# Attention and two gated MLPs on one core: weight loads, roots, row scalings and first products moved in the order, K^T copied by ACT

## What was changed

The raw weights are loaded one slot at a time behind pieces of pairs 4 to 7. The roots and reciprocals of blocks 1 and 2 are taken in steps 1 and 2 and in the steps from 2 on of phase 0, into columns of `x_t` that are free by then. Their row scalings move into the down product of phase 0, two for each f. The pieces of block 0 start behind pair 7, six places apart. The first P1, P5 and P2 stand 12, 8 and 5 places ahead of the end of the attention. ACT copies K^T (Q with b = 1). The banks and some tiles of the MLP change places.

```diff
-            scale = [("R", last, h, 0) ...] + [("RV", last, h, c) ...]
-            scale += [("XN", t, h, c) for t in (1, last) for h, c in HALF_ROWS]
         for j in range(FT):
...
+            if ph == 0 and j in (1, 2):
+                for h in range(2):
+                    yield "R", j, h, 0
...
-            if ph == 0 and j:
-                yield from scale[3 * j - 3:3 * j]
+            if ph == 0 and j > 1:
+                for n in range(4 * RV_PARTS * (j - 2) // (FT - 2), 4 * RV_PARTS * (j - 1) // (FT - 2)):
+                    yield "RV", 1 + n // (2 * RV_PARTS), n // RV_PARTS % 2, n % RV_PARTS
...
+        scale = normed_rows(1) + normed_rows(2) if ph == 0 else []
         for f in range(FT - LAST_F):
...
+            yield from scale[2 * f:2 * f + 2]
...
+    RAW_RING, LW_PAIR = 4, 4
+    NORM_APART = 6
+    AHEAD = (("P1", 12), ("P5", 8), ("P2", 5))
-    order.insert(30, ("LW", 0, 0, 0))
+    for n in range(RAW_RING):
+        order.insert(order.index(("S", LW_PAIR + n, FULL - 1, 0)) + 1, ("LW", n, 0, 0))
...
-    among(BATCH_PAIRS - 1, 16, 8, scaled((0, 0)))
-    first = [("XW", 0, n, 0) for n in range(8)] + [... WA, WS, WB ...]
-    among(2 * BATCH_PAIRS - 1, 16, 8, scaled((0, 1), (1, 0)) + normed_rows(0))
-    among(3 * BATCH_PAIRS - 1, 16, 7, scaled((1, 1)) + first)
+    first = [("RV2", 0, h, c) for h in range(2) for c in range(RV_PARTS)] + normed_rows(0)
+    first += [("XW", 0, n, 0) for n in range(8)] + [... WA, WS, WB ...]
+    among(2 * BATCH_PAIRS - 1, 16, 1, [("R2", 0, h, 0) for h in range(2)])
+    among(2 * BATCH_PAIRS - 1, 22, NORM_APART, first)
+    mlp = [x for t in ... for m in ... for x in phase_order(t * MLPS + m)]
+    for x, behind in AHEAD:
+        mlp.remove((x, 0, 0, 0))
+        order.insert(len(order) - behind, (x, 0, 0, 0))
+    order += mlp
...
-    ring_by = ["ACT" if x[0] in ("T", "R2") else "DVE" for x in ring_use]
+    ring_by = ["ACT" if x[0] in ("T", "R2") or x[0] == "Q" and x[2] == 1 else "DVE" for x in ring_use]
...
-    a_ring, b_bank, c_ring, spare = (4, 6, 0), 5, (7, 1), (2, 3)
+    a_ring, b_bank, c_ring, spare = (4, 0, 6), 5, (1, 7), (2, 3)
...
+        def rms(t, h):
+            return x_t[:, (t - 1) * 2 + h, 0:W] if t else tok_cols(sq_sum, t, h)
...
-                elif kind == "LW":
-                    for k in range(RAW_RING):
-                        load_raw(k)
+                elif kind == "LW":
+                    load_raw(a)
...
# DVE
-                if kind == "Q":
+                if kind == "Q" and b != 1:
# ACT
+                if kind == "Q" and b == 1:
+                    n = ring_use[kind, a, b, c]
+                    if a >= 2:
+                        act.wait_ge(s_ready, unit(a - 2, 0) + 1)
+                    act.wait_ge(ring_ready, n + 1)
+                    apart(act)
+                    for src, dst in plain_copies(a, b, ring_bank[n]):
+                        nc.scalar.activation(dst, src, ACT.Copy).then_inc(act_taken, 1)
# wo_hi of ACT, for n == 0
-                    act.wait_ge(xn_done, TOKENS // W * KT)
-                    act.wait_ge(sq_added, PAIRS)
+                    act.wait_ge(ss_ready, rms_no(2, 1))
# PE, ahead of a pair's scores
+                        ring_taken(pe, ring_use["Q", a, 1, 0])
```

More of the change, by code:

```diff
@@ L128, in step_order @@
             yield "WB", ph, 1, 0
-            last = len(BLOCK_HALVES) - 1
-            scale = [("R", last, h, 0) for h in range(2)] + [("RV", last, h, c) for h in range(2) for c in range(RV_PARTS)]
-            scale += [("XN", t, h, c) for t in (1, last) for h, c in HALF_ROWS]
         for j in range(FT):
@@ L161, in step_order, with normed_rows @@
             yield "P3", ph, j, 0
-            if ph == 0 and j:
-                yield from scale[3 * j - 3:3 * j]
+            if ph == 0 and j > 1:
+                for n in range(4 * RV_PARTS * (j - 2) // (FT - 2), 4 * RV_PARTS * (j - 1) // (FT - 2)):
+                    yield "RV", 1 + n // (2 * RV_PARTS), n // RV_PARTS % 2, n % RV_PARTS
         yield "E2", ph, FT - 1, 0
+    def normed_rows(t):
+        return [("XN", t, h, c) for h, c in HALF_ROWS]
     def phase_order(ph):
@@ L201, in among @@
             at += apart
[L203 to L207, removed]
-    among(BATCH_PAIRS - 1, 16, 8, scaled((0, 0)))
-    first = [("XW", 0, n, 0) for n in range(8)] + [(x, 0, n, 0) for x, n in (("WA", 0), ("WS", 0), ("WB", 0), ("WA", 1), ("WS", 1))]
-    among(2 * BATCH_PAIRS - 1, 16, 8, scaled((0, 1), (1, 0)) + normed_rows(0))
-    among(3 * BATCH_PAIRS - 1, 16, 7, scaled((1, 1)) + first)
-    for t in range(len(BLOCK_HALVES)):
-        for m in range(MLPS):
-            order += phase_order(t * MLPS + m)
+    first = [("RV2", 0, h, c) for h in range(2) for c in range(RV_PARTS)] + normed_rows(0)
+    first += [("XW", 0, n, 0) for n in range(8)] + [(x, 0, n, 0) for x, n in (("WA", 0), ("WS", 0), ("WB", 0), ("WA", 1), ("WS", 1))]
+    among(2 * BATCH_PAIRS - 1, 16, 1, [("R2", 0, h, 0) for h in range(2)])
+    among(2 * BATCH_PAIRS - 1, 22, NORM_APART, first)
+    mlp = [x for t in range(len(BLOCK_HALVES)) for m in range(MLPS) for x in phase_order(t * MLPS + m)]
+    for x, behind in AHEAD:
+        mlp.remove((x, 0, 0, 0))
+        order.insert(len(order) - behind, (x, 0, 0, 0))
+    order += mlp
     S_RINGS = ((4, 5), (0, 1))
@@ L267, in attention_moe_program @@
     raw_use = {x: n for n, x in enumerate(raw_order)}
-    RAW_RING = 4
     raw_places = [n % RAW_RING for n in range(len(raw_order))]
@@ L295, in product_bank, with rms_no @@
         return b_bank if kind == "P2" else c_ring[j % 2] if kind in ("P5", "P3") else a_ring[j % 3]
+    def rms_no(t, h):
+        return (t - 1) * 2 + h + 1
     def rms_bank(h):
@@ L351, in attention_moe_program @@
             wo_sp = [sb(two, f"wo_sp{i}", [P, 2, DM], F32R) for i in range(WO_RING)]
-            th = [sb(two, f"th{i}", [P, W]) for i in range(2)]
-            p1 = sb(two, "p1", [P, W])
+            gate1, p1, th0 = (sb(two, x, [P, W]) for x in ("gate1", "p1", "th0"))
+            u2_0 = sb(two, "u2_0", [P, W])
             u2_gate2_val2 = sb(two, "u2_gate2_val2", [P, 3 * W])
-            u2 = [sb(two, "u2_0", [P, W])[:, :], u2_gate2_val2[:, 0:W]]
+            u2 = [u2_0[:, :], u2_gate2_val2[:, 0:W]]
             gate2, val2 = u2_gate2_val2[:, W:2 * W], u2_gate2_val2[:, 2 * W:3 * W]
@@ L359, in attention_moe_program @@
             u3 = sb(two, "u3", [P, W])
-            gate1 = sb(two, "gate1", [P, W])
+            th = [th0, sb(two, "th1", [P, W])]
             u_sp2 = [sb(two, f"u_sp2_{i}", [P, 2, 2 * W], F32R) for i in range(U_RING)]
@@ L570, in first_use @@
                 if bank in (rms_bank(0), rms_bank(1)):
-                    eng.wait_ge(rms_done, 2)
+                    eng.wait_ge(rms_done, rms_no(2, 1))
             elif bank == BANKS[before][0][2]:
@@ L895, in _ @@
                     w = W // RV_PARTS
-                    x = tok_cols(sq_sum, a, b)[:, c * w:(c + 1) * w]
+                    x = rms(a, b)[:, c * w:(c + 1) * w]
                     if kind == "RV2":
@@ L899, in _ @@
                     else:
-                        dve.wait_ge(rms_done, b + 1)
+                        dve.wait_ge(rms_done, rms_no(a, b))
                     nc.vector.reciprocal(x, x).then_inc(rinv_done, 1)
@@ L907, in _ @@
                     x = tok_cols(x_t[:, c, :], a, b)
-                    nc.vector.scalar_tensor_tensor(out=x, in0=x, scalar=g_col[:, c:c + 1], in1=tok_cols(sq_sum, a, b),
+                    nc.vector.scalar_tensor_tensor(out=x, in0=x, scalar=g_col[:, c:c + 1], in1=rms(a, b),
                                                    op0=ALU.mult, op1=ALU.mult).then_inc(xn_done, 1)
@@ L962, in _ @@
                         dve.wait_ge(si1_done, n)
-                    else:
-                        dve.wait_ge(ring_done, RINGS)
                     apart(dve)
@@ L1054, in _ @@
             for kind, a, b, c in order:
-                if kind == "T":
+                if kind == "Q" and b == 1:
[6 more added lines that the diff above has]
+                        nc.scalar.activation(dst, src, ACT.Copy).then_inc(act_taken, 1)
+                elif kind == "T":
                     n = ring_use[kind, a, b, c]
@@ L1069, in _ @@
                 elif kind == "R":
-                    act.wait_ge(ss_ready, b + 1)
-                    nc.scalar.activation(tok_cols(sq_sum, a, b), psum[:, rms_bank(b), 0:W], ACT.Sqrt, bias=eps_col[:, :],
+                    act.wait_ge(ss_ready, rms_no(a, b))
+                    act.wait_ge(blocks_done, len(SPLITS[0]))
+                    apart(act)
+                    nc.scalar.activation(rms(a, b), psum[:, rms_bank(b), 0:W], ACT.Sqrt, bias=eps_col[:, :],
                                          scale=1.0 / DM).then_inc(rms_done, 1)
@@ L1123, in _ @@
                         act.wait_ge(gate1_done, n)
-                    else:
-                        act.wait_ge(ring_done, RINGS)
                     act.wait_ge(p_ready[kind], n + 1)
@@ L1275, in _ @@
```

(5 more changed lines are left out.)

## What the kernel has to compute

```python
cum = np.cumsum(np.maximum(s, 0.0), axis=-1)
bias = -(cum[:, :, :, None] - cum[:, :, None, :])
scores = np.where(causal, -1e9, scores + np.minimum(bias, 0.0))
attn = softmax(scores)                       # sum + 1e-9
x = (attn @ v) -> [2304, 512]
xn = x / np.sqrt(np.mean(x * x, axis=-1, keepdims=True) + 1e-6) * rms_g
g = xn @ w_gate; silu = g / (1 + exp(-g))    # w_gate, w_val: 512 x 1536
x = (silu * (xn @ w_val)) @ w_out            # w_out: 1536 x 512
# and once more with w2_gate, w2_val, w2_out, without the norm
```

## Baseline

| what | value |
|---|---|
| time, median of 3 | 1102.88 us |
| the profiled execution's own time | 1104.51 us |
| its span | 1102.7 us |
| busy: PE, DVE, ACT, POOL | 95%, 71%, 56%, 66% |
| mean granted TensorE clock | 0.986 |
| PE busy, 0 to 50 us | 33.40 us |
| DVE busy, 180 to 190 us and 210 to 230 us | 8.91 of 10 us, 19.34 of 20 us |
| first product of the MLP | 252.8 us |
| down product of phase 0 begins | 356.11 us |
| first product of phase 1 | 406.06 us |

### Profiler output for the unedited kernel

How to read it: one execution, slowest core, us unless ns; L and a number is a source line. 1 busy time by engine, 2 the same in 40 slices (tenths; PEclk the granted TensorE clock), 3 DMA queues, 4 the chain that set the end, 5 groups by cost and what they waited for, 6 DMA issues and landing times.

```text
span 1102.7 us, 19046 instructions
## 1 busy us (share of the span) xinstructions
PE 1042.4 (95%) x5884; PEld 924.9 (84%) x5884; DVE 777.8 (71%) x1441; ACT 613.1 (56%) x1322; POOL 723.7 (66%) x830
## 2 busy tenths in 40 slices
PE   7699988879989999999999999999999999999998
PEld 3465655547888999997799999999879999999987
DVE  6567668875899457878578754888857776488752
ACT  4477776864645445555356553565545564365633
POOL 3477757688775927869468783687845868358731
PEclk9899989989999999999999999999999999999999
DMA  7655534301212311232312231122241223212111
GB/s 153 175 141 129 139 106 119 97 13 39 78 58 78 96 39 42 75 92 72 124 40 77 77 96 58 39 77 73 82 134 39 76 63 96 73 39 72 64 58 58
DMA packets 153618, 89.71 MB, mean 81 GB/s; under 512 B 62190, under 2 KB 135918, under 8 KB 153518
## 3 DMA queue, kind: packets, MB, share of 16 engines
q1 hardware_dynamic: 148718, 87.30, 27.7%
q10 hardware_dynamic: 4800, 1.18, 0.6%
HBM read 83.67 MB, written 4.79 MB: 80 GB/s over the span
## 4 chain that ended last, share of the span: by engine, by line
PE 61%; DVE 9%; issue 2%; POOL 1%; ACT 1%; DMA 0%; DVEq 0%; ACTq 0%; POOLq 0%
PE psum L1316 41%; PE psum L1193 20%; DVE b_sp L827 1%; DVE x_t L908 1%; DVE u_sp L819 1%; DVE x_t L842 1%; DVE u_raw L1000 1%; DVE a_sp L955 1%; DVE u_gate_val L987 1%; DVE th L997 1%; DVE u_gate_val L977 1%; DMA out<-u_gate_val 0%; DVE u_raw L1007 0%; DVE gate L967 0%; ACT wo_sp L1023 0%
## 5 line engine op out<-in xcount | busy, mean ns | idle before, releaser
L1316 PE MATMUL psum<-b_sp,a_sp 128*128 128x384 f32 x3024 | 533.5, 335 | 10.7 <-DVE u_gate_val L977 5.9
L1316 PEld LDWEIGHTS psum<-b_sp,a_sp 128*128 128x128 f32 x3024 | 522.8, 188 | 20.5 <-DVE u_gate_val L977 9.6
L718 POOL TENSOR_TENSOR wo_sp<-raw,wo_sp 128x512 fp32r<-128x512 f32 x72 | 108.1, 1508 | 100.4 <-ACT wo_sp L1023 100.4
L819 DVE TENSOR_TENSOR u_sp<-u_raw,u_sp 128x768 fp32r<-128x768 f32 x72 | 107.7, 1496 | 78.0 <-ACT u_sp L1031 77.3
L1193 PE MATMUL psum<-wo_sp,u_sp 128*128 128x512 f32 x648 | 149.0, 390 | 4.1 <-DVE u_sp L819 3.4
L1193 PE MATMUL psum<-u_sp,wo_sp 128*128 128x384 f32 x864 | 150.3, 334 | 0.0
L1193 PEld LDWEIGHTS psum<-u_sp,wo_sp 128*128 128x128 f32 x864 | 149.9, 188 | 0.0
L790 POOL TENSOR_TENSOR a_sp<-s,a_sp 128x512 fp32r<-128x512 f32 x72 | 101.2, 1405 | 70.6 <-ACT a_sp L1119 70.6
L1193 PEld LDWEIGHTS psum<-wo_sp,u_sp 128*128 128x128 f32 x648 | 121.2, 188 | 31.1 <-DVE u_sp L819 4.8
L777 POOL TENSOR_TENSOR s<-raw 128x256 f32<-128x256 f32 x72 | 77.0, 1070 | 81.3 <-DVE a_sp L955 81.3
L1067 ACT ACTIVATE probs<-probs,neg_max 128x576 f32<-128x576 f32 (+2 forms) x144 | 82.9, 579 | 41.2 <-DVE neg_max L880 41.0
(11 more groups left out here) (93 smaller groups left out, 1459.8 us busy)
## 6 DMA issues: line engine op xcount, KB each, us to landing
raw<-in_moe_w_gate SPq DMA_DIRECT2D x72, 256.0 KB, 3.0
raw<-in_moe_w_val SPq DMA_DIRECT2D x72, 256.0 KB, 3.4
raw<-in_moe_w_out SPq DMA_DIRECT2D x72, 256.0 KB, 2.9
cum_bc<-cum_scratch SPq DMA_DIRECT2D x16, 512.0 KB, 9.3
out<-u_gate_val SPq DMA_DIRECT2D x18, 256.0 KB, 2.0
cum_tail<-cum_scratch SPq DMA_DIRECT2D x15, 288.0 KB
k_raw<-in_k SPq DMA_DIRECT2D x32, 128.0 KB, 2.9
q_raw<-in_q SPq DMA_DIRECT2D x28, 128.0 KB, 2.7
```

The costliest lines, as they stand in the source:

```text
L718: nc.gpsimd.tensor_tensor(wo_sp[n % WO_RING][:, LO, :], raw_tiles("wo", n), wo_sp[n % WO_RING][:, HI, :].bitcast(FP32), ALU.subtract).then ...
L819: nc.vector.tensor_tensor(us[:, LO, :], u_raw(ph, f), us[:, HI, :].bitcast(FP32), ALU.subtract).then_inc(u_lo_done, 1)
L1316: mm = nc.tensor.matmul(psum[:, bank, 0:W], a_sp[n % GV_RING][:, w, A_PLACE[a_name], kt, :], b_sp[:, B_PLACE[b_name], x, kt, :], start=fre ...
```

## Forecast, written ahead of the run

DVE was taken to bound the densely packed attention pairs, and PE nearly phase 0's steps and the down product. 8 + 8 + 3 + 10.5 - 1 = 28.5 us from 1102.9 gave 1074 us, range 1061 to 1087.

## On the chip

Run time stayed within half a per cent, down by 0.36%.

The changed kernel takes 1100.35 us (median of 20 runs, 1097.58 to 1103.47), the kernel before 1103.93 us (20 runs, 1102.44 to 1107.72). The ratio is 0.9964, 95% interval 0.9955 to 0.9973: faster by 0.36%, some 4 us, where 28.5 us were forecast. The profiled execution took 1101.05 us, its span 1099.3 us.

The account below looks back on a forecast made before the run.

Parts of the forecast that it names:

- Weight loads off the first pairs: First pairs: GpSimd's 10.6 us cum_tail wait behind 2 MB of weights goes when slots load from pair 4 on; 8 us gained.
- leave this path: First pairs: weights asked for from pair 4 on, one slot at a time, no longer delay the cum_tail load; 8 us.
- K^T on ACT: Attention: sixteen K^T copies move to ACT, counted within the 8 us gained there, with no size of its own.
- Late pairs: Attention: eight reciprocals (5 us) removed, K^T copies moved, pieces ended earlier but denser, so DVE bounds those pairs; 8 us gained.
- first products ahead: Last pair: the first P1, P5 and P2, 18 matmuls, move into idle TensorE time; 3 us gained.
- ends the pieces some two pairs earlier: Attention: the extra pieces, packed every sixth place, finish some two pairs sooner; part of the 8 us gained.
- The row behind this term: Attention: TensorE starts 325 matmuls from 50 to 100 us, only 227 from 200 to 250 us, its clock at 0.87.
- Steps of phase 0: MLP phase 0: without row scalings PE nearly bounds again; seven slow steps at 1.5 us give 10.5 us gained.
- needs some 7.0 us: Phase 0: DVE's time per step with 1.6 reciprocals (about 1.0 us) instead of scalings, against 7.3 us for PE.
- The last step and the down product: Phase 0's down product: sixteen scalings, 15.3 us, move there and barely fit; 1 us lost.
- the scalings fit: Down product: 15.3 us of scalings barely fit, as DVE works 25.17 of 50 us and PE 49.81; minus 1 us.
- The other side: Slower, chance 0.04: dense pieces make five pairs each 5 us longer, scalings stretch the down product by 15 us; 1110 us.

## Afterwards

### Why the forecast of 28.5 us less was wrong

The direction was right, the size was not: some 4 us (ratio 0.9964, interval 0.9955 to 0.9973) of 28.5. The main cause is that the moved pieces landed in stretches with no room for them: the weight loads in pairs 4 to 7, where they hold up SyncE's issues, so that the mask loads (cum_tail) come late; the splits and weight preparations in pairs where DVE or GpSimd was then full; and the reciprocals in steps of phase 0 where DVE and GpSimd slow each other.

In the profiled executions the stretches account for it. Up to pair 9, 8 us were forecast and 1.6 lost; from pair 9 to step 1, 11 forecast and 4.3 gained; in the steps to step 11, 10.5 forecast and 5.4 gained; in the last step and the down product, 1 us of loss forecast and 4.8 lost. That leaves 3.3 us. Places are taken at marks: the start of the maximum of a pair's tail tile, and of the gate addition of a step. Point by point:

- **Weight loads off the first pairs, 8 us.** The stall went, and the mark of pair 2 came 5.4 us earlier, after an opening 2.3 us later. The step that failed is that the loads "leave this path": they only changed pairs. SyncE issues them in one order with the q, k, v and mask loads. Two q issues that follow weight loads last 3.6 to 4.7 us in place of 0.9, and the next pair's mask load, cum_tail, is issued later by it. The load itself takes 8.8 to 9.7 us from issue to use there, and 9.1 to 9.3 us with no weight loads near it. GpSimd waits for it 14.3 us in total between 60 and 140 us, 2.7 us before the change. With the loads at one early point and all else changed, pair 2 came 9.1 us later, but pairs 5 to 8 took 48.6 us and not 58.9, and the time was the same within the noise (ratio 0.9952, interval 0.9937 to 0.9968). The Trainium skill (*DMA: Bandwidth & Descriptors*, "Queues, rings and completion order") says that on each DMA engine the descriptors of one issuing engine's ring are consumed in ring order; no run here shows whether that is what holds the q issues.
- **K^T on ACT.** It was counted as part of the relief in attention. It is neutral in the pairs, and the marks are 2.3 us later from the start, where ACT issues its loads first. With K^T back on DVE the ratio was 0.996 (0.9943 to 0.9977), so it explains neither gain nor loss.
- **Late pairs, 8 us, and first products ahead, 3 us.** From pair 9 to the gate of step 1 the gain was 4.3 us (131.8 to 127.5). The step that failed is that the change "ends the pieces some two pairs earlier" was taken as a gain; it is a move. Pairs 12 and 13 took 40.5 us in place of 29.8, DVE full in the one (18.38 of 19 us), GpSimd in the other (20.51 of 22), while pair 14 got 5.0 and the passage to step 1 10.4 us shorter. With the weight preparation moved to the last pair, pair 13 lost 8.7 us and pair 14 and the passage took 10.8 us more; with the pieces seven places apart the pairs evened out, and their sum grew by 1.1 us. From pair 11 to step 1 it took 97.1 to 99.7 us in the changed kernel and all six variants, and 99.9 us in the kernel before. How the 4.3 us split between the first products ahead, the fewer reciprocals and the clock of the passage was not tried. The row behind this term, 227 matmuls from 200 to 250 us, was also read too simply: about 70 of them start after 230 us, in the passage to the MLP and at a clock of 0.77, so it is no measure of full pairs alone.
- **Steps of phase 0, 10.5 us.** The gain between the gates of steps 1 and 11 was 5.4 us (83.2 to 77.8). The step that failed is that DVE "needs some 7.0 us": it priced DVE's list at the durations of the old order. In the new order DVE's two weight splits of a late step fall together with GpSimd's and last 1503 and 1630 ns, in the old one 778 and 953 on the mean. That is 1.4 us more, just what parts 7.0 from the measured 8.4 us. With GpSimd's splits shortened they last 419 and 681 ns, the steps take 7.3 us and the same stretch 73.3 us, 9.9 less than before: the 10.5 would have been nearly right without this. The Trainium skill (*SBUF — State Buffer*, "Who interferes with whom") states it as a rule, that a DVE instruction with two SBUF inputs contends with a GpSimd instruction that reads SBUF; the trace agrees, and the reciprocals, which have one input, kept their 0.72 us.
- **The last step and the down product, 1 us of loss.** It was 4.8 us. The last step is 2.4 us longer, with two reciprocals (1.27 us) in DVE's chain there, and the down product took 52.3 us in place of 49.9; with its scalings shortened it took 50.6 us. The step that failed is that the scalings fit because DVE works 25.17 of 50 us there. That is a mean over the stage: after the change DVE is busy 27.34 of the first 28 us and 16.06 of the next 24.
- **The other side.** The path to a slower kernel was named with its real parts, dense pairs and a stretched down product, but as a tail case; in a milder form it was the likely one. Its own prices, 25 us for the pairs and 14 us more for the down product, add up to some 1113 us and not to 1110.

### What to carry to other kernels

Before work or a transfer is credited with its full length for leaving a stretch, find the engine and the queue that it meets where it goes, and price it there: if the trace shows that one full, the sum is a move and not a gain. Price DVE's two-input subtractions by what GpSimd will do beside them, since the same subtraction took 0.4 us in some steps and 1.5 in others. And put marks at pair and step starts in both traces, because a total that hardly moves can hide moves of 8 to 10 us in both directions.

### What the runs showed of the hardware

- A 128x256 subtraction on DVE from two SBUF tiles took 412 to 422 ns alone and some 1500 ns beside GpSimd's splits; additions with one operand in PSUM stayed at 541 to 558 ns in both.
- Two q issues on SyncE that follow two weight loads lasted 3.6 to 4.7 us, 0.9 us without them; the cum_tail load that follows them took 8.8 to 9.7 us from issue to use, and 9.1 to 9.3 us with the weights loaded early.
- 256 KB weight loads took 5.7 us (gate) and 10.5 us (val) to landing from 78 to 137 us, the cum_bc load of 512 KB 10.0 us.
- Single executions of one kernel spread more than the effects of some edits: 1097.58 to 1103.47 us over 20 runs of the changed kernel, and pair 3 took 15.7 us in two of the profiled variants and 12.7 us in the changed kernel, with the same order of work up to there. Marks of one profile are good to some 3 us where DMA is in the path.
